# Attention's side work a step sooner, and a third spare place for the mixture's matrices

## What was changed

Inside attention the second half of a group's products with V moves from step 5 to step 4 of the six, the copy and the turning of the output each move one step ahead, and so do the slots of the preparation (the cluster scores two steps). In the soft mixture there are three spare places for second-layer matrices in place of two; the first of them is filled during the experts, and its room comes out of space that GpSimd's DMA descriptors had and out of a buffer that now shares another's room.

```diff
--- before.py
+++ after.py
@@ -144,10 +144,10 @@
     SCALE = float(D) ** -0.5
 
     CENT, CENT_T, HOT = 0, 1, (2, 3)
-    SLOT_AT = {3: CENT, 4: CENT_T, 8: HOT[0], 10: HOT[1]}
-    ASSIGN_AT = {4: (0, 1), 5: (2, 3), 6: (4,)}
-    ROWS_AT = {8: 0, 10: 1}
-    PV_AT = {2: (0, 1, 2), 5: (3, 4, 5)}
+    SLOT_AT = {1: CENT, 3: CENT_T, 7: HOT[0], 9: HOT[1]}
+    ASSIGN_AT = {3: (0, 1), 4: (2, 3), 5: (4,)}
+    ROWS_AT = {7: 0, 9: 1}
+    PV_AT = {2: (0, 1, 2), 4: (3, 4, 5)}
     LAST_PV_AT = [STEPS - 2 + 2 * tile for tile in range(HALF)]
     N_SLOT, N_ACT, N_CUT = 4, 3, 4
 
@@ -374,11 +374,12 @@
                     act.wait_ge(max_done, step + 1)
                     nc.scalar.activation(probs[step % RING][:, :, :], sc[step % 2], ACT.Exp, bias=row_max[:, step % 4:step % 4 + 1],
                                          accum_out=den[:, step % (2 * UT):step % (2 * UT) + 1]).then_inc(probs_ready, 1)
-                if step % GS == 0 and step >= 2 * GS:
-                    act.wait_ge(pv_done, step // GS - 1)
-                    if step > 2 * GS:
-                        act.wait_ge(back_done, step // GS - 2)
-                    nc.scalar.activation(out_t[:, :], pv_of(step // GS - 2), ACT.Copy).then_inc(out_copied, 1)
+                if step % GS == GS - 1 and step >= 2 * GS - 1:
+                    group = step // GS - 1
+                    act.wait_ge(pv_done, group + 1)
+                    if group > 0:
+                        act.wait_ge(back_done, group)
+                    nc.scalar.activation(out_t[:, :], pv_of(group), ACT.Copy).then_inc(out_copied, 1)
                 if slot_at(step) == CENT:
                     copy_close(unit + 1)
                 if unit + 1 < s.UNITS and n in ROWS_AT:
@@ -465,7 +466,7 @@
                     dve.wait_ge(turned_b, step - LAG + 1)
                     nc.vector.tensor_copy(p_t[group % 2][:, HALF:T, h, tt * P:(tt + 1) * P],
                                           pt_b.rearrange("p (t n) -> p t n", t=HALF)).then_inc(copied_b, 1)
-                if step % GS == 1 and step >= 2 * GS:
+                if step % GS == 0 and step >= 2 * GS:
                     group = step // GS - 2
                     at = group * GS % (2 * UT)
                     dve.wait_ge(probs_ready, (group + 1) * GS)
@@ -564,7 +565,7 @@
                         last.then_inc(turned, 1)
                 if n % GS in PV_AT:
                     chunks = PV_AT[n % GS]
-                    group = (step - GS - LAG - chunks[0]) // GS
+                    group = step // GS - 1
                     if group >= 0 and group < GROUPS - 1:
                         par = group // 2 % 2
                         if chunks[0] == 0:
@@ -594,13 +595,13 @@
                                                     start=(c == 0), stop=(c == T - 1), tile_position=(0, h * D))
                     if tile == HALF - 1:
                         last.then_inc(pv_done, 1)
-                if n % GS == 1 and step >= 2 * GS:
+                if n % GS == 0 and step >= 2 * GS:
                     group = step // GS - 2
                     back, gate_ps = back_of(group)
                     pe.wait_ge(out_copied, group + 1)
                     if group > 0:
                         pe.wait_ge(x_done, group)
-                    if unit + 1 < s.UNITS and n > 1:
+                    if unit + 1 < s.UNITS and n > 0:
                         pe.wait_ge(assign_link, (unit + 1) * 4 + 2)
                     if group == 0:
                         pe.wait_ge(gate_loaded, 80)
@@ -775,7 +776,7 @@
             v.tensor_scalar(shared.list_rows[0:s.TILE, 0:s.COLS], lists_ps, k["dummy_f"][0:s.TILE, 0:1], None, ALU.add)
 
 
-def experts(nc, s, k, w1, w2, v1, phi, dram, shared):
+def experts(nc, s, k, w1, w2, v1, v2, phi, dram, shared):
 
 
 
@@ -795,6 +796,7 @@
         shared.hold_sums()
         h_hi, h_lo = sb("h_hi", [P, FC, N], F32R), sb("h_lo", [P, FC, N], F32R)
         assert 2 * FC * N >= s.NT * DM
+        shared.hold_second_layer_slot(ctx)
         rows = sb("rows", [TL, TT, DM])
         x_hi, x_lo = sb("x_hi", [P, KC, N], F32R), sb("x_lo", [P, KC, N], F32R)
         y_t = sb("y_t", [P, KC, N])
@@ -836,6 +838,8 @@
                 sp.wait_ge(gathered[t], 16)
             sp.dma_start(shared.phi[:, :, :], phi.rearrange("(c p) n -> p c n", p=P)).then_inc(shared.phi_loaded, 16)
             for e in range(1, E):
+                if e == 2:
+                    shared.load_ahead(sp, v2)
                 if e >= 2:
                     n, off = chunk_range(sp, e - 1)
                     sp.wait_ge(y_done, off * KC)
@@ -1113,17 +1117,19 @@
     with ExitStack() as ctx:
         sb = lambda name, shape, dt=F32: ctx.enter_context(nc.sbuf_tensor(name, shape, dt))
         sem = lambda name: ctx.enter_context(nc.semaphore(name))
-        EXTRA = 2
+        EXTRA = 3
         assert shared.sums_at == -(-nc.sbuf_base // 32) * 32
-        sb("sums_room", [P, NT * DM])
+        sums_room = sb("sums_room", [P, 2 * s.FC * s.CHUNK])
+        assert 2 * s.FC * s.CHUNK >= NT * DM + GT * P
         x2 = shared.x2
+        assert shared.ahead_at == -(-nc.sbuf_base // 32) * 32
         extra = sb("soft_extra", [P, EXTRA * KC * F])
         out_sb = extra[:, 0:NT * DM].rearrange("p (t n) -> p t n", t=NT)
         slots = shared.soft_slots
         w1s = [y.rearrange("p (c n) -> p c n", c=KC) for y in slots]
         w2_at = [extra[:, u * KC * F:(u + 1) * KC * F] for u in range(EXTRA)]
         w2_at += [x2[:, :, :].rearrange("p t n -> p (t n)")[:, 0:KC * F]] + slots[:E - EXTRA - 1]
-        w2s = [y.rearrange("p (c n) -> p c n", c=FC) for y in w2_at]
+        w2s = [shared.ahead] + [y.rearrange("p (c n) -> p c n", c=FC) for y in w2_at[1:]]
         parts_at, ys_at = shared.slot_at[6], shared.slot_at[5]
         comb_parts = nc.alloc_sbuf_tensor_at("comb_parts", [P, 2, NT, P], F32R, offset=parts_at)
         ys_parts = nc.alloc_sbuf_tensor_at("ys_parts", [P, 2, DM], F32R, offset=ys_at)
@@ -1132,7 +1138,7 @@
         phi_s = shared.phi
         room = sb("soft_room", [P, KC * GT * P])
         xt = [room[:, c * GT * P:(c + 1) * GT * P] for c in range(KC)]
-        proj = sb("proj", [P, GT * P])
+        proj = sums_room[:, NT * DM:NT * DM + GT * P]
         disp = sb("disp", [P, NT, SL])
         comb = sb("slot_comb", [P, NT, SL])
         some_max = sb("some_max", [P, G, SL])
@@ -1166,7 +1172,7 @@
         out_ps = [psum[:, 4 + j, :] for j in range(4)]
 
         phi_loaded = shared.phi_loaded
-        w2_loaded = [sem(f"w2_loaded{e}") for e in range(E)]
+        w2_loaded = [shared.ahead_loaded] + [sem(f"w2_loaded{e}") for e in range(1, E)]
         w2_rest = sem("w2_rest")
         x_loaded = shared.sums_loaded
         slot_loaded = shared.slot_loaded
@@ -1194,7 +1200,7 @@
         def _(sp):
             for u in range(shared.EARLY, E):
                 shared.load_soft(sp, w1, u)
-            for e in range(E):
+            for e in range(1, E):
                 if e == EXTRA:
                     sp.wait_ge(si_done, 1)
                 elif e > EXTRA:
@@ -1445,6 +1451,7 @@
         self.slot_loaded = [sem(f"slot_loaded{u}") for u in range(s.E2)]
         self.sums_loaded = [sem(f"sums_loaded{g}") for g in range(s.NT // s.SUMS)]
         self.x_stored = [sem(f"x_stored{j}") for j in range(s.XRING)]
+        self.ahead_loaded = sem("ahead_loaded")
         self.piece_hi = sem("piece_hi")
         self.phi = sb("phi_s", [P, s.KC, s.SLOTS])
         self.phi_loaded = sem("phi_loaded")
@@ -1470,6 +1477,16 @@
         self.sums_at = -(-self.nc.sbuf_base // 32) * 32
         self.x2 = self.nc.alloc_sbuf_tensor_at("x2", [P, s.NT, s.DM], F32, offset=self.sums_at)
 
+    def hold_second_layer_slot(self, ctx):
+
+        self.ahead_at = -(-self.nc.sbuf_base // 32) * 32
+        s = self.s
+        ahead = ctx.enter_context(self.nc.sbuf_tensor("soft_ahead", [P, s.KC * s.F], F32))
+        self.ahead = ahead[:, :].rearrange("p (c n) -> p c n", c=s.FC)
+
+    def load_ahead(self, sp, v2):
+        sp.dma_start(self.ahead, v2[0].rearrange("(c p) n -> p c n", p=P)).then_inc(self.ahead_loaded, 16)
+
     def load_sums(self, sp, y):
         s = self.s
         rows = y[0:s.TOK, :].rearrange("(p t) n -> p t n", t=s.NT)
@@ -1572,7 +1589,7 @@
             attention(nc, s, k, const_done, q, k_in, v, centroids, w_gate, w_noise, noise, w1, w2, x_all, dram, shared, start, finish)
             routing(nc, s, k, w1, w2, shared)
         shared.hold_second(ctx)
-        experts(nc, s, k, w1, w2, v1, phi, dram, shared)
+        experts(nc, s, k, w1, w2, v1, v2, phi, dram, shared)
         soft_mixture(nc, s, k, v1, v2, dram, shared, out)
 
 
@@ -1586,7 +1603,7 @@
     from concourse import mybir as _mybir
     from concourse.bass_utils import run_bass_kernel_spmd as _run
 
-    nc = _bacc.Bacc("TRN2", target_bir_lowering=False, num_devices=1)
+    nc = _bacc.Bacc("TRN2", target_bir_lowering=False, num_devices=1, dynamic_dma_scratch_size=2048)
     arrays, args = {}, []
```

## What the kernel has to compute

```python
q_assign = np.argmax(np.einsum('bhsd,hcd->bhsc', q_n, c_n), axis=-1)
k_assign = np.argmax(np.einsum('bhsd,hcd->bhsc', k_n, c_n), axis=-1)
scores = np.where(q_assign[..., :, None] == k_assign[..., None, :], scale * q @ k.T, -1e9)
attn = softmax(scores)                    # (2, 8, 768, 768)
x = heads_to_rows(attn @ v)               # (1536, 512)
...
for e in range(8):                        # top 2 of 8, float32
    out[mask] += top2_w * (np.maximum(x[mask] @ w1[e], 0.0) @ w2[e])
...
logits = x @ phi                          # (1536, 32)
slot_input = softmax(logits, 0).T @ x
for e in range(8):                        # moe2_w1, moe2_w2: 512x1024 and 1024x512
    slot_out[e] = np.maximum(slot_input[e] @ w1[e], 0.0) @ w2[e]
return softmax(logits, 1) @ slot_out
```

## The kernel as it stood

| what | value |
|---|---|
| median of 3 runs | 717.84 us (716.9 to 720.14) |
| profiled execution: own time, span | 719.64 us, 717.3 us |
| TensorE busy | 651.9 us (91%) |
| VectorE, ScalarE, GpSimd busy | 382.7, 318.5, 237.5 us |
| DMA moved | 105.23 MB, mean 147 GB/s |
| GB/s in the last five of 40 slices | 258 394 343 363 178 |

### One profiled run, no edit

The page is one execution under the profiler, slowest core; times in us unless marked ns, Lnnn a source line. Parts: engine busy times, 40 slices in busy tenths (PEclk is TensorE's granted clock), DMA queues, the critical chain, the costliest instruction groups (busy, mean ns, idle before and its releaser), DMA issues.

```text
span 717.3 us, 10960 instructions
## 1 busy us (share of the span) xinstructions
PE 651.9 (91%) x4018; PEld 543.9 (76%) x4018; DVE 382.7 (53%) x626; ACT 318.5 (44%) x567; POOL 237.5 (33%) x312
## 2 busy tenths in 40 slices
PE   2899999999999991899999999999999999947986
PEld 1767767777776771899999999999999999734334
DVE  6767787886878766455344353534344441123222
ACT  5666665756666754024344342534243341112002
POOL 8993827456380000340413214060504123200000
PEclk9999999999999996599999999999999999978998
DMA  8902020202201000262744628090826958679994
GB/s 283 339 1 87 1 89 17 74 23 67 89 1 46 1 23 23 64 192 92 228 104 166 164 102 229 12 312 8 264 67 202 298 215 267 183 258 394 343 363 178
DMA packets 48514, 105.23 MB, mean 147 GB/s; under 512 B 6168, under 2 KB 14360, under 8 KB 48080
## 3 DMA queue, kind: packets, MB, share of 16 engines
q1 hardware_dynamic: 39712, 86.17, 33.9%
q0 software_dynamic: 8752, 18.38, 10.9%
HBM read 87.54 MB, written 16.99 MB: 146 GB/s over the span
## 4 chain that ended last, share of the span: by engine, by line
PE 52%; DMA 3%; DVE 1%; SPq 1%; issue 1%; ACT 0%; DVEq 0%; POOLq 0%; ACTq 0%
PE psum_c L911 13%; PE psum_c L913 12%; PE psum_c L912 12%; PE psum_d L1279 2%; DMA w_plain<-in_moe_w 2%; PE psum_c L933 2%; PE psum_c L906 1%; PE psum_c L945 1%; PE psum_d L1227 1%; PE psum_c L947 1%; PE psum_c L946 1%; PE psum_c L958 1%; SPq L1206 1%; PE psum_d L1260 1%; DMA x<-y_sums 1%
## 5 line engine op out<-in xcount | busy, mean ns | idle before, releaser
L889 POOL DMA_INDIRECT y_sums<-y_rows,give x32 | 52.0, 1625 | 204.8 <-ACT y_rows L1001 189.6
L462 DVE TENSOR_REDUCE row_max<-psum_a 128x1 f32<-128x768 f32 x96 | 91.5, 954 | 37.6 <-PE psum_a L553 37.1
L375 ACT ACTIVATE probs<-psum_a,row_max 128x768 f32<-128x768 f32 x96 | 86.5, 902 | 31.1 <-DVE row_max L462 30.0
L911 PE MATMUL psum_c<-x_hi,w_parts 128*128 128x416 f32 x256 | 91.2, 356 | 0.6 <-DVE h_lo L1060 0.6
L913 PE MATMUL psum_c<-x_lo,w_parts 128*128 128x416 f32 x256 | 90.3, 353 | 0.0
L912 PE MATMUL psum_c<-x_hi,w_parts 128*128 128x416 f32 x256 | 90.0, 352 | 0.0
L1060 DVE SCALAR_TENSOR_TENSOR h_lo<-psum_c,h_hi 128x416 fp32r<-128x416 f32 x64 | 37.8, 590 | 96.0 <-ACT h_hi L1011 95.9
L1537 DVE TENSOR_TENSOR w_parts<-w_plain,w_parts 128x2048 fp32r<-128x2048 f32 x30 | 68.6, 2289 | 32.6 <-ACT w_parts L1515 32.6
L563 PE MATMUL psum_a<-ident,probs 128*128 128x128 f32 x576 | 82.5, 276 | 3.3 <-DVE p_t L466 3.3
L911 PE MATMUL psum_c<-h_hi,w_parts 128*128 128x416 f32 x224 | 80.0, 357 | 0.0
L1011 ACT ACTIVATE h_hi<-psum_c 128x416 fp32r<-128x416 f32 x64 | 33.2, 518 | 104.1 <-PE psum_c L913 104.1
(11 more groups left out here) (233 smaller groups left out, 1064.1 us busy)
## 6 DMA issues: line engine op xcount, KB each, us to landing
w_plain<-in_moe_w SPq DMA_DIRECT2D x34, 1024.0 KB, 12.1
w_plain<-in_moe_w SPq DMA_DIRECT2D x12, 2048.0 KB, 13.9
soft_extra<-in_moe_w SPq DMA_DIRECT2D x2, 2048.0 KB, 24.5
y_sums<-zeros POOLq DMA_DIRECT2D x13, 256.0 KB, 10.0
early_room<-in_q SPq DMA_DIRECT2D x8, 384.0 KB, 4.2
early_room<-in_k SPq DMA_DIRECT2D x8, 384.0 KB, 4.5
early_room<-in_v SPq DMA_DIRECT2D x16, 192.0 KB, 2.5
x_rows<-x_all SPq DMA_DIRECT2D x8, 384.0 KB, 3.4
```

The lines of the kernel that those rows point to most:

```text
L375: nc.scalar.activation(probs[step % RING][:, :, :], sc[step % 2], ACT.Exp, bias=row_max[:, step % 4:step % 4 + 1], accum_out=den[:, step % ...
L462: nc.vector.tensor_reduce(row_max[:, step % 4:step % 4 + 1], sc[step % 2], AX.XY, ALU.max, negate=True).then_inc(max_done, 1)
L889: nc.gpsimd.indirect_dma_start(out=dram["y"], out_offset=bass.IndirectOffsetOnAxis(ap=give[:, t:t + 1], axis=0), in_=y_rows[:, t, :], in_o ...
L911: nc.tensor.matmul(out, hi, a_hi, start=first, stop=False)
```

## Forecast, written ahead of the run

TensorE was taken to bound attention. Terms of -1 us (loop), +4 us (first unit) and -3.5 us (mixture) summed to -0.5 us, no real change: 717.0 us predicted, range 712 to 722 us.

## Timing with the edit

Change in run time: +0.43%.

The changed kernel takes 720.46 us (719.98 to 721.3) against 717.77 us for the kernel before on the same chip: ratio 1.0043, 95% interval 1.0025 to 1.0061. It is slower by about 3 us.

The account below looks back on a forecast made before the run.

Parts of the forecast that it names:

- attention's loop: Attention's repeated steps: the 6.1 us of copy waits largely remain, only first V products and cluster scores change neighbours; -1 us.
- the start: First unit of attention: cluster scores at step 1 wait for GpSimd's scaled q, holding step 2 until 25.4 us; +4 us.
- the mixture: Second layer: one 2.1 MB matrix arrives during the experts, queue ends 5.8 us sooner, removing the 3.6 us wait; -3.5 us.
- a clock that stays low: First unit, after TensorE's wait for scaled q: may cost more than the 4.7 us less 0.8 us; within the +4 us.
- each piece stays one step behind what it needs: Attention: copy, turning, assignment and one-hot rows move one step together, so the 6.1 us of copy waits largely remain.
- The smaller descriptor space: GpSimd's opening issues: they need twice the 7.2 us, so scaled q comes 7 us later still; about 724 us.

## Review

### Why the prediction was wrong

It forecast 717.0 us, no real change, and the kernel takes 720.46 us, 0.43% more. Its sum had -1 us for attention's loop, +4 us for the start and -3.5 us for the mixture, so -0.5 us (717.3 us from the median of 717.84; the forecast was put at 717.0). With the sizes read from the runs the sum is +3.8 us. Of the 4.3 us between the two, 1.9 are the end of attention, which had no term, 1.2 the start, which was put too low, 1.0 the gain of the loop, which didn't come, and 0.2 the mixture. The kernel is slower mainly because of the start.

- **The main cause of the slowdown: the first unit's cluster scores, put at +4 us.** The mechanism was right. Moved from step 3 to step 1, they reach TensorE at 19.9 us, while GpSimd, busy with the issues that zero the sums, has the scaled q at 24.7 us. TensorE takes its products in program order, so step 2 stood behind them, and TensorE idled for 4.79 us. The term was too small: at step 10 of the 96 the changed kernel was 5.2 us behind. The prediction said that a clock that stays low may cost more, but gave that only 0.1 us (4.7 - 0.8 = 3.9, put at 4). In the run, pairs of score products that elsewhere take 0.61 and 0.51 us still took 1.01 and 0.84 us after the pause, until about 31 us. With the preparation of unit 1 back at its old steps the kernel took 716.1 us. With all the new steps kept and only GpSimd's order turned round (scale q first, zero the sums after) it took 712.8 us, 7.6 us less than the changed kernel and 0.84% less than the kernel before. So the step is good; its input was late.
- **The end of attention, not in the sum at all: +1.9 us.** The prediction said that each piece stays one step behind what it needs because all move together. That held inside the units: the waits for the output's copy stayed at 6.1 us. But the products with V of the last group have steps of their own, which didn't move. The division of the group ahead moved in front of VectorE's last copy of turned probabilities, waited 1.72 us for TensorE, and TensorE then waited 1.03 us for that copy; waits of 0.65 and 0.34 us came a little before it. With the last three groups at their old steps these waits vanish, and the time from step 87 to the last turning back of the output falls from 31.07 us to the old 29.19. That kernel took 719.0 us; the interval of that time touches the changed kernel's, so the trace carries this point.
- **The loop, put at -1 us** without a row behind it, gave nothing. The wait for turned probabilities fell by 1.7 us, but the one-hot turnings got new waits on the division (1.4 us). From step 27 to step 75, each the fourth step of its unit, the distance to the kernel before grew from 5.2 to 5.7 us, so the new spacing costs about half a microsecond there.
- **The mixture, put at -3.5 us,** was right: the kernel before with the third spare place and the early load alone took 714.9 us, ratio 0.9954, or 3.3 us less. No wait of the second layer for DMA was left. One thing came with it: the output products, which began at a granted clock of 0.62 after the pauses, began at 1.00.
- **The smaller descriptor space,** named as the strongest way to a slower kernel, cost nothing: 7.25 us for the thirteen issues, 7.23 before.

With the measured terms the sum is 5.2 + 1.9 - 3.3 = 3.8 us, against a measured 3.1 us (0.43% of 717.8) with an interval of 1.8 to 4.4. With unit 1's preparation and the last three groups both back at their old steps the kernel took 715.9 us (ratio 0.9963), close to the third place alone: start and end account for what attention lost, but for about half a microsecond, at most about 1 us, in the units between.

### What to carry to other kernels

When work is moved earlier in an in-order schedule, check its input on the first and last rounds of the loop by the clock, not by the step: in the first round another engine may still be on its opening work, and in the last round pieces with a timetable of their own don't move along. A late input can be cheaper to mend at its producer (here one 0.8 us operation ahead of 7.8 us of issues) than by giving up the new place. A pause of TensorE is to be priced with the slower products behind it, not by its length alone. And where pieces have moved within a loop, two traces are to be compared at equal places of its rounds.

### What the runs showed of the hardware

- A pause near the start cost more than itself here: with the 4.8 us pause step 4 began 7.5 us later than without it. Where the cluster scores followed step 1 without a pause, the score products were at 0.61 and 0.51 us from 20.85 us on. In the kernel before, after a pause of 0.8 us, they came to that pace at about 24 us; in the changed kernel, after 4.8 us, at 31.4 us. In the kernel with the last three groups at their old steps, which starts in the same way, it was about 28.8 us, so the length of the slow stretch varies between executions. The granted clock reads 1.00 in all these stretches, so the rows here don't show the clock as the reason; the pairs begin 0.64 us apart at the slow pace and 0.35 us at the fast one, a ratio of 1.8 like the one in the next point, which makes the clock likely and no more.
- After the pauses in the second layer the granted clock does show it: 0.57 from 703 to 707 us in the kernel before, which lies between the two levels of 1.2 and 2.4 GHz and so is a stretch mostly at the lower, with output products 0.43 us apart where they are 0.23 us apart later, a ratio of 1.9. The Trainium skill (TensorE: Matmul & The Clock Gate, "What's actually happening") says that the default state is throttled and activity releases it; the rows agree, as the output products begin slow after the pauses and speed up while they run.
- The profiled execution of the kernel with the third place alone ran its first layer's opening 6.2 us at a granted clock of 1.00, where the kernel before and the changed one had 0.72. No experiment here was about that, and why isn't settled; its span of 709.8 us is for that reason no measure of the change.
